# A span of 232 keys instead of 256 per query block in a windowed attention with two feed-forwards

## What was changed

The keys of a query block are laid out anew: 96 of the block to its left, its own 128, then the 8 global keys, 232 in all. Scores, bias, exponential and scaling work on 232 columns; the transposes take columns 0 to 127 and 104 to 231, and the product with the left part uses 104 rows. The arrays in memory stay as they were packed, so the value load takes five transfers and each second half of the keys one more, of 8 keys. The distances of the global keys are set in two VectorE steps, in place of one. MAX_LOCAL goes from 121 to 97.

```diff
-WIN = 2 * P
-MAX_LOCAL = P - GLOBALS + 1
-KW = P + (BLOCKS - 1) * WIN
+BACK = 96
+OWN_END = BACK + P
+WIN = OWN_END + GLOBALS
+LEFT_KEYS = WIN - P
+MAX_LOCAL = BACK + 1
+PACK = 2 * P
+KW = P + (BLOCKS - 1) * PACK
...
-    K_COLS = (slice(0, P + 2 * WIN), slice(P + 2 * WIN, KW))
+    KEYS_END = [P] + [P + n * PACK + GLOBALS for n in range(1, BLOCKS)]
+    K_COLS = (slice(0, KEYS_END[2]), slice(KEYS_END[2], KW))
+    LAST_GLOBALS, FIRST_GLOBALS = slice(KW, KW + GLOBALS), slice(P, P + GLOBALS)
+    QK_STEP, V_STEP = (32, 48), 80
...
-    SETUP_STEPS, STEPS_PER_PAIR = 4, 2
+    SETUP_STEPS, STEPS_PER_PAIR = 5, 2
...
+    def keys_of(n):
+
+        return slice(0, WIN) if n % BLOCKS else slice(BACK, OWN_END)
...
+                if half:
+                    sp.dma_start(k_sb[b][:, LAST_GLOBALS], k_win[b, pair_no][:, FIRST_GLOBALS]).then_inc(qk_loaded[b][1], 16)
...
         def load_v(b, pair_no):
-            sp.dma_start(v_sb[b][:], v_win[b, pair_no]).then_inc(v_loaded[b], 16)
+            src, own, left = v_win[b, pair_no], slice(1, BLOCKS), slice(BLOCKS, 2 * BLOCKS - 1)
+            sp.dma_start(v_sb[b][:, 0], src[:, 0]).then_inc(v_loaded[b], 16)
+            sp.dma_start(v_sb[b][0:P - GLOBALS, own], src[GLOBALS:P, own]).then_inc(v_loaded[b], 16)
+            sp.dma_start(v_sb[b][P - GLOBALS:P, own], src[0:GLOBALS, left]).then_inc(v_loaded[b], 16)
+            sp.dma_start(v_sb[b][0:BACK, left], src[P - BACK:P, left]).then_inc(v_loaded[b], 16)
+            sp.dma_start(v_sb[b][BACK:LEFT_KEYS, left], src[0:GLOBALS, own]).then_inc(v_loaded[b], 16)
...
-                pbuf, lo = n % PB, 0 if n % BLOCKS else P
+                pbuf, keys = n % PB, keys_of(n)
                 pool.wait_ge(dve_step, n // 2 * STEPS_PER_PAIR + SETUP_STEPS + 2)
                 for h in range(2):
-                    pv, j = probs[pbuf][:, h, lo:WIN], n % 2 * 2 + h
+                    pv, j = probs[pbuf][:, h, keys], n % 2 * 2 + h
...
+        act.dma_start(k_sb[0][:, LAST_GLOBALS], k_win[0, 0][:, FIRST_GLOBALS]).then_inc(qk_loaded[0][1], 16)
...
-            act.activation(probs[pbuf][:, h, lo:WIN], negs[n % NB_NEGS][h][:, lo:WIN], ACT.Exp, scale=-1.0,
+            act.activation(probs[pbuf][:, h, keys], negs[n % NB_NEGS][h][:, keys], ACT.Exp, scale=-1.0,
...
-        of_globals = dist[:].rearrange("p (n c) -> p n c", c=P)[:, 0:3:2, 0:GLOBALS]
-        dve.scalar_tensor_tensor(of_globals, keyno[:], nl_col, of_globals, ALU.max, ALU.min).then_inc(dve_step, 1)
-        dve.wait_ge(dve_step, 4)
+        for globals_at in (slice(OWN_END, WIN), slice(WIN, WIN + GLOBALS)):
+            of_globals = dist[:, globals_at]
+            dve.scalar_tensor_tensor(of_globals, keyno[:], nl_col, of_globals, ALU.max, ALU.min).then_inc(dve_step, 1)
+        dve.wait_ge(dve_step, 5)
...
-            dve.tensor_tensor_reduce(negs[buf][h][:, lo:WIN], src, bs, -SCALE, 3.0e38, ALU.add, ALU.min,
+            dve.tensor_tensor_reduce(negs[buf][h][:, keys], src, bs, -SCALE, 3.0e38, ALU.add, ALU.min,
...
-                kc = slice(WIN * i - P, WIN * i + P) if i else slice(0, P)
-                dst = scores_of(n, h)[:, 0 if i else P:WIN]
+                kc = slice(PACK * i - BACK, KEYS_END[i]) if i else slice(0, P)
+                dst = scores_of(n, h)[:, keys_of(n)]
...
-                        mm = pe.transpose(turned_at(n, r, 2 * half + h), probs[n % PB][rows, h, half * P:(half + 1) * P],
+                        first = (LEFT_KEYS if i else BACK) if half else 0
+                        mm = pe.transpose(turned_at(n, r, 2 * half + h), probs[n % PB][rows, h, first:first + P],
...
-                pe.wait_ge(v_loaded[b], 16 * pr + 16)
+                pe.wait_ge(v_loaded[b], V_STEP * (pr + 1))
...
-                    c = (2 * half + h) * P
-                    mm = pe.matmul(dst, v_sb[b][:, v_block, h * D:(h + 1) * D], probs_t[n // 2 % TB][:, n % 2, c:c + P],
+                    c, keys = (2 * half + h) * P, slice(0, P if half else LEFT_KEYS)
+                    mm = pe.matmul(dst, v_sb[b][keys, v_block, h * D:(h + 1) * D], probs_t[n // 2 % TB][keys, n % 2, c:c + P],
```

More of the change, by code:

```diff
@@ L84, in attention_feed_forwards @@
     tok_raw = at("tok_raw", [P, KT, T], F32, TOK_LO)
-    slot_bytes = 4 * (S + KW + (2 * BLOCKS - 1) * P)
+    slot_bytes = 4 * (S + KW + GLOBALS + (2 * BLOCKS - 1) * P)
     q_sb = [at(f"q_sb{b}", [P, S], F32, B_HI + b * slot_bytes) for b in range(B)]
-    k_sb = [at(f"k_sb{b}", [P, KW], F32, B_HI + b * slot_bytes + 4 * S) for b in range(B)]
-    v_sb = [at(f"v_sb{b}", [P, 2 * BLOCKS - 1, P], F32, B_HI + b * slot_bytes + 4 * (S + KW)) for b in range(B)]
+    k_sb = [at(f"k_sb{b}", [P, KW + GLOBALS], F32, B_HI + b * slot_bytes + 4 * S) for b in range(B)]
+    v_sb = [at(f"v_sb{b}", [P, 2 * BLOCKS - 1, P], F32, B_HI + b * slot_bytes + 4 * (S + KW + GLOBALS)) for b in range(B)]
     w = WORK
@@ L101, in attention_feed_forwards @@
     w += PB * SLICE
-    probs_t = [at(f"probs_t{i}", [P, 2, 2 * WIN], F32, B_LO + 16 * KB + i * 2 * SLICE) for i in range(TB)]
+    probs_t = [at(f"probs_t{i}", [P, 2, 2 * PACK], F32, B_LO + 16 * KB + i * 2 * SLICE) for i in range(TB)]
     w = WORK + 22 * KB
@@ L113, in attention_feed_forwards @@
     warm = at("warm", [P, P], F32, B_LO + 16 * KB)
-    keyno = at("keyno", [P, 2, GLOBALS], F32, B_LO)
+    keyno = at("keyno", [P, GLOBALS], F32, B_LO)
     small = at("small", [P, 160], F32, WORK + 28 * KB + 512)
@@ L208, in turned_at @@
     def turned_at(n, r, first):
-        return banks(4 + r, 1)[:, n % 2 * WIN + first * D:n % 2 * WIN + (first + 1) * D]
+        return banks(4 + r, 1)[:, n % 2 * PACK + first * D:n % 2 * PACK + (first + 1) * D]
     def sem(name):
@@ L331, in load_first_qk @@
                 q_part = slice(part.start * P, part.stop * P)
-                k_part = slice(max(WIN * part.start - P, 0), WIN * part.stop - P)
+                k_part = slice(KEYS_END[part.start - 1] if part.start else 0, KEYS_END[part.stop - 1])
                 sp.dma_start(q_sb[0][:, q_part], q_t[0, 0][:, q_part]).then_inc(loaded, 16)
@@ L381, in _ @@
                 for half in range(2):
-                    sp.wait_ge(qk_loaded[b][half], 32)
-                sp.wait_ge(v_loaded[b], 16)
+                    sp.wait_ge(qk_loaded[b][half], QK_STEP[half])
+                sp.wait_ge(v_loaded[b], V_STEP)
             with sp.Fori(0, BLOCKS) as i:
@@ L389, in _ @@
                         sp.dma_start(fq[:], q_t[b, pr][:, bass.ds(i * P, P)]).then_inc(f_loaded, 16)
-                        own = k_win[b, pr][:, 0:KW - P].rearrange("p (n c) -> p n c", c=WIN)[:, :, 0:P]
+                        own = k_win[b, pr][:, 0:KW - P].rearrange("p (n c) -> p n c", c=PACK)[:, :, 0:P]
                         sp.dma_start(fk[:, 0:BLOCKS - 1, :], own).then_inc(f_loaded, 16)
@@ L427, in _ @@
                            pattern=[[-1, P]], channel_multiplier=1).then_inc(pool_const, 1)
-        pool.iota(rel[:, 0:WIN], pattern=[[-1, WIN]], base=P, channel_multiplier=1,
+        pool.iota(rel[:, 0:WIN], pattern=[[-1, WIN]], base=BACK, channel_multiplier=1,
                   allow_small_or_imprecise_dtypes=True).then_inc(pool_const, 1)
@@ L432, in _ @@
                   allow_small_or_imprecise_dtypes=True).then_inc(pool_const, 1)
-        pool.iota(keyno[:], pattern=[[0, 2], [1, GLOBALS]], base=0, channel_multiplier=0,
+        pool.iota(keyno[:], pattern=[[1, GLOBALS]], base=0, channel_multiplier=0,
                   allow_small_or_imprecise_dtypes=True).then_inc(pool_const, 1)
         pool.wait_ge(pool_const, 4)
-        pool.affine_select(out=rel[:, 0:WIN], in_=rel[:, 0:WIN], compare_op=ALU.is_ge, fill=BIG, base=P,
+        pool.affine_select(out=rel[:, 0:WIN], in_=rel[:, 0:WIN], compare_op=ALU.is_ge, fill=BIG, base=BACK,
                            pattern=[[-1, WIN]], channel_multiplier=1).then_inc(pool_const, 1)
@@ L454, in _ @@
                 for half in range(2):
-                    pool.wait_ge(qk_loaded[b][half], 32)
-                pool.wait_ge(v_loaded[b], 16)
+                    pool.wait_ge(qk_loaded[b][half], QK_STEP[half])
+                pool.wait_ge(v_loaded[b], V_STEP)
             pool.iota(frel[:], pattern=[[-1, S]], base=0, channel_multiplier=1,
@@ L573, in attend_exp @@
         def attend_exp(n, h):
-            par, pbuf, lo = n % 2, n % PB, 0 if n % BLOCKS else P
+            par, pbuf, keys = n % 2, n % PB, keys_of(n)
             act.wait_ge(shifted_ready, 2 * n + h + 1)
@@ L586, in attend_copy @@
             act.wait_ge(turned_ready, n + 2)
-            src = banks(4, 1)[:, lo:2 * WIN].rearrange("p (c q) -> p c q", q=D)
+            src = banks(4, 1)[:, lo:2 * PACK].rearrange("p (c q) -> p c q", q=D)
             dst = probs_t[n // 2 % TB][:].rearrange("p u (c q) -> p (u c) q", q=P)[:, lo // D:, 0:D]
@@ L944, in attend_shift @@
                 dve.wait_ge(window_ready, h + 1)
-            lo = 0 if i else P
+            keys = keys_of(n)
             if h == 0 and n >= NB_NEGS:
```

(8 more changed lines are left out.)

## The computation

```python
scores = scale * q @ k.T                      # n_global, n_local = 8, 96
rel = pos[:, None] - pos[None, :]
is_global = pos[None, :] < n_global
is_local = (rel >= 0) & (rel < n_local)
dist = where(is_global & ~is_local, n_local, abs(rel))
scores = where(is_global | is_local, scores - slopes * dist, -1e9)
a = softmax(scores)                           # the sum gets + 1e-9
x = (a @ v) laid out as tokens x (heads * 64)
h = x @ w_in; x = (P(h) / Q(h)) @ w_out       # 512 -> 2048 -> 512, cubic over quadratic
h = x @ w2_in; out = layernorm(h * softmax(h)) * g @ w2_out   # 512 -> 1024 -> 512
```

## Baseline

| | before |
|---|---|
| median of the runs | 474.04 us |
| the profiled execution, its own time | 473.91 us |
| its span in the profile | 471.7 us |
| granted TensorE clock | 1.0 throughout |
| busy over the span: TensorE, its weight loads | 462.5 us (98%), 379.0 us (80%) |
| VectorE, ScalarE, GpSimd | 396.4 us (84%), 288.1 us (61%), 92.2 us (20%) |
| shares of the chain that ended last: TensorE, VectorE, ScalarE | 84%, 8%, 6% |
| share of ScalarE's exponentials (L580) in that chain | 5% |
| the same step of that chain, twelve blocks apart, starts at | 21.88, 36.85, 51.83 us |
| TensorE's idle time in 0 to 125 us, longest releasers | copy L589 2.6 us, setup 1.1 us, first keys 0.8 us |

### Its profile

One profiled execution on the slowest core, in us unless ns is written; L12 is line 12 of the kernel. 1 busy time (PEld: TensorE's weight loads), 2 busy tenths in 40 slices (PEclk: granted clock), 3 DMA queues, 4 the chain that ended last, 5 costly groups with the idle time before them and its releaser, 6 DMA issues.

```text
span 471.7 us, 7456 instructions
## 1 busy us (share of the span) xinstructions
PE 462.5 (98%) x2734; PEld 379.0 (80%) x2734; DVE 396.4 (84%) x725; ACT 288.1 (61%) x503; POOL 92.2 (20%) x159
## 2 busy tenths in 40 slices
PE   7899999999999999999999999999999999999997
PEld 5677778778888888888888888888888888888887
DVE  6899988999999979898889899998678889775770
ACT  6999997656666666455555655554355645654451
POOL 5989960000000000000000000000193043010100
PEclk9999999999999999999999999999999999999999
DMA  8999865000000000000022422330500000011011
GB/s 309 352 339 333 308 240 181 1 0 1 0 1 0 0 1 1 1 0 0 2 89 90 152 93 89 106 110 31 179 0 24 22 23 25 0 46 44 1 44 46
DMA packets 13718, 38.78 MB, mean 82 GB/s; under 512 B 1776, under 2 KB 4464, under 8 KB 12528
## 3 DMA queue, kind: packets, MB, share of 16 engines
q1 hardware_dynamic: 11808, 32.45, 18.9%
q0 software_dynamic: 1296, 5.24, 3.8%
q10 hardware_dynamic: 576, 0.60, 0.4%
HBM read 35.13 MB, written 3.15 MB: 81 GB/s over the span
## 4 chain that ended last, share of the span: by engine, by line
PE 84%; DVE 8%; ACT 6%; issue 1%; DMA 1%; DVEq 0%
PE ps L1556 8%; PE ps L1557 8%; PE ps L1555 8%; PE ps L1485 8%; PE ps L1486 8%; PE ps L1487 8%; ACT probs L580 5%; PE ps L1620 4%; PE ps L1622 4%; PE ps L1621 4%; PE ps L1630 3%; PE ps L1628 3%; PE ps L1629 3%; PE ps L1602 2%; PE ps L1448 2%; PE ps L1429 2%
## 5 line engine op out<-in xcount | busy, mean ns | idle before, releaser
L1485 PE MATMUL ps<-tok_hi,bank_a_hi 128*128 128x512 f32 x192 | 75.2, 392 | 0.8 <-DVE poly L1102 0.6
L1555 PE MATMUL ps<-gate_hi,bank_b_hi 128*128 128x512 f32 x192 | 74.8, 390 | 0.2 <-issue 0.2
L1486 PE MATMUL ps<-tok_lo,bank_a_hi 128*128 128x512 f32 x192 | 74.7, 389 | 0.0
L1487 PE MATMUL ps<-tok_hi,bank_a_lo 128*128 128x512 f32 x192 | 74.7, 389 | 0.0
L1557 PE MATMUL ps<-gate_hi,bank_b_lo 128*128 128x512 f32 x192 | 74.7, 389 | 0.0
L1556 PE MATMUL ps<-gate_lo,bank_b_hi 128*128 128x512 f32 x192 | 74.7, 389 | 0.0
L655 ACT ACTIVATE quad<-ps 128x1024 f32<-128x1024 f32 x23 | 23.7, 1029 | 51.2 <-DVE rest L1116 51.2
L580 ACT ACTIVATE probs<-negs,small 128x256 f32<-128x256 f32 (+1 forms) x96 | 46.0, 489 | 0.5 <-DVE small L951 0.4
L485 POOL TENSOR_SCALAR probs<-probs,small 128x256 f32<-128x256 f32 (+1 forms) x96 | 43.8, 474 | 10.1 <-DVE small L962 9.9
L1485 PEld LDWEIGHTS ps<-tok_hi,bank_a_hi 128*128 128x128 f32 x192 | 36.1, 188 | 9.5 <-DVE poly L1102 1.4
L658 ACT ACTIVATE absh<-ps,small 128x1024 f32<-128x1024 f32 x23 | 25.7, 1116 | 29.1 <-PE ps L1557 29.1
(11 more groups left out here) (174 smaller groups left out, 1016.4 us busy)
## 6 DMA issues: line engine op xcount, KB each, us to landing
v_sb<-in_v_win SPq DMA_DIRECT2D x8, 704.0 KB, 5.9
bank_a_raw<-in_w_in SPq DMA_DIRECT2D x4, 1024.0 KB, 8.2
bank_b_raw<-in_w_out SPq DMA_DIRECT2D x4, 1024.0 KB, 7.0
out_dram<-out_sb SPq DMA_DIRECT2D x11, 256.0 KB, 2.0
q_sb<-in_q_t SPq DMA_DIRECT2D x14, 192.0 KB, 4.6
k_sb<-in_k_win SPq DMA_DIRECT2D x7, 384.0 KB, 6.8
k_sb<-in_k_win SPq DMA_DIRECT2D x7, 320.0 KB, 4.8
bank_a_raw<-in_w_in SPq DMA_DIRECT2D x8, 256.0 KB, 2.7
```

Source lines behind the costliest of these rows:

```text
L1485: pe.matmul(banks(bank, 1), bank_a_hi[:, f, ws], x_hi, start=(k == 0), stop=False)
L1486: pe.matmul(banks(bank, 1), bank_a_hi[:, f, ws], x_lo, start=False, stop=False)
L1487: mm = pe.matmul(banks(bank, 1), bank_a_lo[:, f, ws], x_hi, start=False, stop=(k == KT - 1))
L1555: pe.matmul(banks(4 + k, 1), bank_b_hi[:, f, ws], g_hi, start=first, stop=False)
```

## Forecast, written ahead of the run

The prediction took ScalarE to bound the attention: -1.6 us of exponentials + 0.2 us of setup = -1.4 us, with 0.1 to 0.2 us allowed for loads. It forecast 472.7 us, range 471.8 to 475.8.

## Timing with the edit

New time over old: 1.0196, so slower.

The changed kernel takes 483.27 us, the median of six runs (480.98 to 486.09), beside 474.05 us before (474.00 to 474.43); the ratio is 1.0196, with a 95% interval of 1.0176 to 1.0217. It is slower by 9.2 us, and its runs scatter over 5 us where those of before scatter over 0.4. The profiled execution has a span of 481.9 us, 10.2 us more than the 471.7 us of before.

What follows compares the result with a forecast made beforehand.

Steps and rivals of the forecast that it cites:

- The work taken off the binding engine: Attention, ScalarE: 24 columns fewer in each of 80 exponentials at 0.85 ns a column, 1.6 us less.
- one more small step in the setup: Setup, on the path: one more small VectorE step, estimated to add 0.15 to 0.2 us.
- The loads off the path: Attention loads: five transfers per value load and 32-byte key pieces eat DMA slack; 0.1 to 0.2 us allowed.
- The case on the other side: Attention: value loads land at 7.9 us against 7.5, delaying key and weight loads; 475.5 us; slower by over 0.2%: chance 0.23.
- six stalls of 0.4 to 0.5 us: Attention, in the slower case: six stalls from late loads, gain gone where TensorE waits, said to make 475.5 us.
- The slack: DMA engines in the attention: busy 0.93 and 0.85 of the time, the rest taken as room for the added transfers.

## Review

### Why the prediction was wrong

**The cause.** The change made the attention's instructions shorter and its value loads slow. Each value load had been one transfer over all 128 partitions; it became five, four of them over 120, 8, 96 and 8 partitions. Loads cut by partitions like this kept the DMA engines busy longer for the same bytes (59.0 ns of engine time per KB for 44.5) and slowed the whole transfers beside them, so TensorE waited 6.4 us for values and 4.0 us for keys where it had waited 0.8 us for loads in all. The same cut of the value load put alone into the kernel before (own blocks in 120 and 8 partitions, left blocks in 96 and 32) cost 10.8 us (485.01 beside 474.19). The narrower work with whole loads took 472.08 us beside 474.19, so the change is +10.8 and some -2 us, against +9.2 measured. Behind the longest waits TensorE also ran at half its clock (0.50 of full in 40 to 42 and in 74 to 76 us); by the mean clock of 0.993 over the span of 481.9 us that took 3.4 us at most, an estimate, and is part of the price of the waits.

What it is about such a cut was shown on plainer ones: a load in partitions 0 to 63 and 64 to 127 cost 16.2 us, and one in even and odd partitions, with as many transfers and packets, nothing that can be told from noise. That the changed kernel's pieces lose by the same thing, reaching one side of partition 64 more than the other, is inferred: 120 partitions are 64 and 56, 96 are 64 and 32, and both pieces of 8 lie on one side.

**The work taken off the binding engine: right, a little small.** The prediction held that ScalarE bounds the attention and that 24 columns fewer in 80 exponentials give 80 x 24 x 0.85 ns = 1.6 us, or 1.4 us with a longer setup. With the narrower work and whole loads an exponential fell from 507 to 489 ns, 80 x 18 ns = 1.4 us, the span fell by 1.5 us (471.7 to 470.2) and the median by 2.1 us. The 0.2 us charged for one more small step in the setup is not to be seen: with whole loads the first exponentials of the chain of waits start at 6.00 us, before at 6.10.

**The loads off the path, at 0.1 to 0.2 us: the step that failed.** The prediction saw DMA shares of 0.93 and 0.85 and called what was left slack that the new transfers would only eat. It priced them by bytes, packets and issues. By that measure they are indeed cheap: a value load in five transfers over all 128 partitions, with 640 packets for 128, cost 0.9 us, and the small key pieces 0.4 us, within the noise. What it had no term for was which partitions a transfer covers: with the compute and the bytes of before, the changed kernel's kind of cut cost 10.8 us, not 0.1 to 0.2. 64 partitions from 0 and 64 from 64, the same 128 packets, cost 16.2 us (490.31 beside 474.09), and 64 even and 64 odd ones 0.3 us, within the noise (474.65 beside 474.31). The Trainium skill (SBUF — State Buffer, section "Door 1: The DMA port swizzle") gives the rule, and the runs agree: by its table the halves reach eight ports each, even and odd partitions all 16. An estimate from that table, for pieces that run one after another at a rate set by the ports they reach, makes a load in halves last twice as long as a whole one, in thirds of 32, 64 and 32 partitions one and a half times, in even and odd partitions the same. The median value packets took 387, 336 and 215 ns, for 215 in a whole load, which is 1.8, 1.6 and 1.0 times, and the measured losses of 16.2, 6.3 and 0.3 us are in that order.

**The case on the other side: the right wait, the wrong reason, too small.** The prediction named value loads that land after the 7.5 us of six blocks, with key and weight loads delayed behind them, and put that at 475.5 us, from four more issues at 1.5 us. (Its six stalls of 0.4 to 0.5 us are 2.4 to 3.0 us; 475.5 comes of that only with the gain of 1.4 us kept. With the gain gone as well, as it says, they make 476.4 to 477.0, above its own range.) The waits came as named. But the issues were not the cause, and a loss of 1.5 us was named where 9.2 came, since it took the packets' own times as fixed. An 8192-byte packet of the weights went from 309 to 441 ns in the median, the landing of a 1024 KB load of the first weights from 8.2 to 11.5 us, and the loading queue's share from 83.4% to 98.6% at fewer bytes (13.69 for 15.36 MB, 10 to 60 us). That left next to no idle time in which a delay could be made up. The range of 471.8 to 475.8 us had its upper end there and was far too narrow.

**The slack was smaller than it looked.** The prediction took shares of 0.93 and 0.85 for room. Cutting only the own blocks by partitions (120 and 8) cost 3.0 us, only the left ones (96 and 32) 2.0 us, and either alone brought the loading queue from 83.4% to 97.7% and 97.6%, in 10 to 60 us. Both together cost 10.8 us, more than the sum. At most 3.4 us of that excess of 5.8 is TensorE's clock, which fell in that kernel alone of the three while the attention ran; that the rest comes of a queue with no room left is argued and not shown.

**What stays open.** Of the own blocks' two transfers, 120 rows and 8 rows, the runs don't tell which costs more. By the Trainium skill (DMA: Bandwidth & Descriptors, section "Why a DMA increments its semaphore by 16 and not by 1") 120 rows would use 15 engines and 8 rows eight, worked out from its rule. The traces bear on that: the records of the semaphores fit 9 updates for a transfer of 8 rows and 16 for any other, 120 rows included, which agrees with eight engines and one further update for 8 rows, and doesn't tell 15 engines from 16 for 120. So with these pieces the number of engines is a rival to the side of partition 64, and no kernel separates them; with halves, with even and odd partitions and with 96 and 32 rows every transfer had 16 updates, and there it is none. The trace doesn't name the engine of a packet.

### What to carry to other kernels

Before splitting a load, ask which partitions each piece covers, not only how many bytes and packets it has: pieces that cover all 128 partitions and cut what each of them holds cost 0.9 us here, pieces that take every second partition nothing clear of noise, and pieces that cut the partitions in ranges 2.0 to 16.2 us. If rows must be reordered, do it where the data are laid out. And where the DMA engines are busy 0.85 to 0.93 of the time in the stretch that the change touches, a transfer "off the path" needs a term of its own, with the rate at which it and its neighbours run.

### What the runs showed of the hardware

- With whole loads a packet's time was close to a straight line in its size: medians of 9 ns for 32 bytes, 27 for 512, 65 for 1536, 121 for 3072, 215 for 5632 and 309 for 8192. The line through the first and the last has a fixed part of some 8 ns. Small packets were not what cost the time.
- One-sided transfers slow others. Weight packets of whole transfers took 513 ns in place of 309 beside value loads in halves, and 309 beside even and odd ones.
- The records of the value loads' semaphores fit 16 updates for each transfer of 32, 64, 96, 120 or 128 rows, and 9 for each of 8 rows.
- TensorE's granted clock dropped from 2.4 to 1.2 GHz for part of 30 to 50 us and of 70 to 80 us in the changed kernel (1.00 up to 470 us before). It was busy for 0.41 us in 38 to 40 us, and for 1.34 us in 70 to 74 us, waiting for loads; the clock was 0.50 of full in 40 to 42 and in 74 to 76 us, and full again from 44 and from 78 us:

```profile
30.00:40.00 10.00, 8.00 (x120) 5.94 (x118) 8.88 (x51) 9.92 (x39) 9.32 (x20) 0.97 1.06 293
40.00:50.00 10.00, 10.00 (x148) 8.13 (x144) 7.08 (x39) 7.14 (x27) 6.86 (x17) 0.86 1.04 290
...
70.00:80.00 10.00, 7.34 (x52) 5.45 (x49) 4.27 (x10) 5.22 (x11) 4.25 (x7) 0.83 0.54 204
```

  The drops came behind the waits, and no run here separates their price from that of the waits themselves; 3.4 us is its upper bound, from the mean clock of 0.993.
